# One result store moved ahead of GpSimd's closings of experts' rows, and two closings moved from GpSimd to SyncE

**Profile.** How to read it: one execution, slowest core, us unless ns; L and a number is a source line. 1 busy time by engine, 2 the same in 40 slices (tenths; PEclk the granted TensorE clock), 3 DMA queues, 4 the chain that set the end, 5 groups by cost and what they waited for, 6 DMA issues and landing times.

```text
span 707.2 us, 12963 instructions
## 1 busy us (share of the span) xinstructions
PE 680.8 (96%) x4002; PEld 523.3 (74%) x4002; DVE 434.8 (61%) x1049; ACT 404.9 (57%) x990; POOL 164.1 (23%) x229
## 2 busy tenths in 40 slices
PE   7899999999988999999999999999999999999895
PEld 5555555656568998988898898889889988864342
DVE  5766666666637666567656765676567656735222
ACT  3676666676746565656565656565656565542121
POOL 2867676767630000001000200020002000103111
PEclk9999999999999999999999999999999999999999
DMA  8455755553310000200020002000200010089170
GB/s 199 107 157 133 182 152 154 133 156 98 97 60 28 1 1 1 90 0 11 0 89 0 9 0 89 0 0 0 89 0 12 0 45 0 8 294 316 42 257 25
DMA packets 79375, 53.73 MB, mean 76 GB/s; under 512 B 61192, under 2 KB 64264, under 8 KB 79328
## 3 DMA queue, kind: packets, MB, share of 16 engines
q1 hardware_dynamic: 75792, 50.34, 23.8%
q0 software_dynamic: 2016, 1.99, 1.1%
q10 hardware_dynamic: 1520, 0.82, 0.5%
HBM read 41.18 MB, written 16.28 MB: 81 GB/s over the span
## 4 chain that ended last, share of the span: by engine, by line
PE 61%; DVE 5%; issue 2%; DMA 1%; ACT 0%; POOLq 0%; POOL 0%; DVEq 0%; ACTq 0%
PE hidden L940 9%; PE rows_out L953 9%; PE hidden L942 9%; PE rows_out L951 9%; PE hidden L941 9%; PE rows_out L952 9%; PE rows_out L1061 3%; PE hidden L1046 2%; PE turned_y L978 1%; DMA softplus_done<-x_sorted 1%; DVE log L1326 1%; DVE g L1327 1%; PE misc L987 1%; DVE series L1323 1%; PE misc L996 1%
## 5 line engine op out<-in xcount | busy, mean ns | idle before, releaser
L940 PE MATMUL hidden<-x_parts,w_in_high 128*128 (+1 forms) x384 | 132.6, 345 | 2.2 <-DVEq L1329 2.2
L1154 ACT ACTIVATE mag<-hidden 128x384 f32<-128x384 f32 x96 | 47.3, 493 | 150.9 <-PE hidden L942 150.7
L942 PE MATMUL hidden<-x_parts,w_in_low 128*128 (+1 forms) x384 | 129.4, 337 | 0.0
L941 PE MATMUL hidden<-x_parts,w_in_high 128*128 (+1 forms) x384 | 129.3, 337 | 0.0
L890 POOL DMA_INDIRECT x_sorted<-y,slot x18 | 20.5, 1137 | 416.5 <-DVE slot L1378 412.8
L953 PE MATMUL rows_out<-w_out_high,g_low 128*128 128x512 f32 x288 | 114.1, 396 | 0.0
L951 PE MATMUL rows_out<-w_out_high,g_high 128*128 128x512 f32 x288 | 113.6, 395 | 0.4 <-DVE g_low L1336 0.4
L952 PE MATMUL rows_out<-w_out_low,g_high 128*128 128x512 f32 x288 | 113.4, 394 | 0.0
L940 PEld LDWEIGHTS hidden<-x_parts,w_in_high 128*128 128x128 f32 x384 | 72.1, 188 | 10.4 <-DVEq L1329 3.8
L444 ACT ACTIVATE probs<-scores,neg_max 128x128 f32<-128x128 f32 (+3 forms) x128 | 67.1, 530 | 20.6 <-DVE neg_max L520 16.8
L266 POOL TENSOR_SCALAR probs<-probs,inverse 128x128 f32<-128x128 f32 (+3 forms) x128 | 65.6, 531 | 52.0 <-DVE inverse L541 52.0
(11 more groups left out here) (178 smaller groups left out, 1067.1 us busy)
## 6 DMA issues: line engine op xcount, KB each, us to landing
whole_w<-in_moe_w_dram SPq DMA_DIRECT2D x12, 1024.0 KB, 11.0
x_heads<-x_pair SPq DMA_DIRECT2D x16, 288.0 KB, 2.1
x_raw<-x_heads SPq DMA_DIRECT2D x6, 768.0 KB, 5.6
out_dram<-y SPq DMA_DIRECT2D x6, 768.0 KB, 4.1
q_nat<-in_q_dram SPq DMA_DIRECT2D x32, 128.0 KB, 2.7
v_nat<-in_v_dram SPq DMA_DIRECT2D x32, 128.0 KB, 2.4
stage<-in_moe_w_in_dram SPq DMA_DIRECT2D x8, 512.0 KB, 4.3
stage<-in_moe_w_out_dram SPq DMA_DIRECT2D x8, 512.0 KB, 3.6
```

The lines of the kernel that those rows point to most:

```text
L940: nc.tensor.matmul(o, win["high"][:, k, cols], high, start=(k == 0), stop=False)
L941: nc.tensor.matmul(o, win["high"][:, k, cols], low, start=False, stop=False)
L942: last = nc.tensor.matmul(o, win["low"][:, k, cols], high, start=False, stop=(k == K - 1))
```

**Timings so far.**

| what | value |
|---|---|
| time, median of 3 runs (range) | 710.13 us (709.37 to 711.04) |
| profiled execution: its time, its span | 708.8 us, 707.2 us |
| TensorE busy | 680.8 us, 96% of the span |
| VectorE busy | 434.8 us, 61% |
| ScalarE busy | 404.9 us, 57% |
| GpSimd busy | 164.1 us, 23% |
| chain that ended last: TensorE, VectorE, issue, DMA | 61%, 5%, 2%, 1% |

**Computes.**

```python
def _moe2_ref(x, w_skip, w_gate, w1, w2):
    do_compute = x @ w_skip > 0
    out = x.copy()
    xc = x[do_compute]
    logits = xc @ w_gate
    e_idx = np.argmax(logits, axis=1)
    ...                                   # gate_w: softmax of logits at e_idx
    for e in range(E):
        mask = e_idx == e
        h = np.maximum(xc[mask] @ w1[e], 0.0)
        y[mask] = gate_w[mask, None] * (h @ w2[e])
    out[do_compute] = xc + y

def reference(...):
    attn_out = _attn_ref(q, k, v)         # 4 x 8 heads, 576 positions, 64 values
    x = attn_out.transpose(0, 2, 1, 3).reshape(2304, 512)
    x = _moe_ref(x, w_in, w_out)          # softplus(x @ w_in) @ w_out, d_ff = 2048
    return _moe2_ref(x, w_skip, w_gate, w1, w2)
```

**Change tried.** GpSimd issues the store of the first result right behind its last scatter of sorted rows, then its closings, and only then waits for that store and frees the result buffer. It closes three experts instead of five, and SyncE closes five instead of three. The wait for a store is split off from its issue, into `stored`; the loop over early tiles begins at the second tile.

```diff
--- before
+++ after
@@ -762,7 +762,7 @@
                 queue.dma_start(x_sorted[bass.ds(entry(engine, FIRST_FREE, e, E * EACH - ROUND), ROUND), :], empty[:])\
                     .then_inc(s[closed], 16)
 
-        CLOSED_BY_POOL = 5
+        CLOSED_BY_POOL = 3
 
         block = late.enter_context(nc.Block())
 
@@ -897,8 +897,6 @@
                     pool.sem_inc(c["result_free"], 1)
                 sort(n)
 
-            close(pool, nc.gpsimd, range(E - CLOSED_BY_POOL, E), "closed_by_pool")
-
             def store_tile(g):
                 pool.wait_ge(c["result_ready"], g + AHEAD + 1)
                 pool.sem_inc(c["waited"], 1)
@@ -906,21 +904,30 @@
                     out=out, out_offset=bass.IndirectOffsetOnAxis(ap=result_to[:, 0:1], axis=0),
                     in_=result, in_offset=None, bounds_check=N - 1, oob_is_err=False)\
                     .then_inc(c["result_stored"], 16)
+
+            def stored(g):
                 pool.wait_ge(c["result_stored"], 16 * (g + 1))
                 pool.sem_inc(c["result_free"], 1)
 
             pool.wait_ge(s["tally_ready"], 1)
             pool.wait_ge(s["rows_stored"], 16 * (BLOCKS - 1))
             early_tiles = all_early(pool)
+
             with pool.If(early_tiles > 0):
-                with pool.Fori(0, early_tiles) as number:
+                store_tile(0)
+            close(pool, nc.gpsimd, range(E - CLOSED_BY_POOL, E), "closed_by_pool")
+            with pool.If(early_tiles > 0):
+                stored(0)
+                with pool.Fori(1, early_tiles) as number:
                     store_tile(number)
+                    stored(number)
             pool.wait_ge(s["tally_ready"], 3)
             pool.wait_ge(s["rows_stored"], 16 * BLOCKS)
             later_tiles = all_later(pool)
             with pool.If(later_tiles > 0):
                 with pool.Fori(0, later_tiles) as number:
                     store_tile(early_tiles + number)
+                    stored(early_tiles + number)
 
         @block.tensor
         def _(pe):
```

**After the run.** Change in run time: -0.41%.

The changed kernel took 706.75 us, the median of 7 executions (706.21 to 708.38), against 710.02 us for the kernel before in 7 (708.39 to 711.04). The ratio is 0.9959, with a 95% interval of 0.9946 to 0.9972: 2.0 to 3.8 us faster. The profiled execution took 706.7 us with a span of 705.1, 2.1 us less than that of the kernel before in either.

What follows compares the result with a forecast made beforehand. The prediction took TensorE's 3.00 us wait for the second result as the bound: about 2.5 us gained at the output product, about 2.1 us left after the later load, so 710.1 - 2.1 = 708.0 us, range 706.9 to 709.6.

Steps and rivals of the forecast that it cites:

- this wait: TensorE before the third early tile's output product: 3.00 us waiting for the second result sets the time.
- the store's new place: First store ahead of GpSimd's closings: buffer free near 653.3, about 2.5 us earlier.
- The start of the store: GpSimd's first store: starts near 647.75 + 1.2 = 648.95 and ends near 649.9.
- The closings: GpSimd's three closings behind the store: end near 652.7 with register work, the last about 0.8 us later than before.
- The way to the output product: Third early tile: buffer free near 653.3, TensorE's output product moves from 657.89 to about 655.4.
- The 2.5 us called the most that the change can give: Result buffer: free about 2.5 us earlier, the upper limit of the gain around the change.
- What is given back: Load, copy and turning of the first later rows: a later last closing leaves about 2.1 us of 2.5.
- the load's issue: SyncE's load of the first later rows: near 655.6, as GpSimd's last closing ends about 0.8 us later.
- The turning: TensorE's transpose of the first later rows: at 661.15 before, cannot start before about 659.0.
- 2.1 us: Whole kernel: the gain left after the turning reaches the end through the later tiles, 710.1 - 2.1 = 708.0 us.
- slower case: Closings behind the store slow or landing late: load 4 us later, turning near 662.5, kernel 711.6 us; slower's chance 0.07.

**Why the prediction was right in its direction and short in its size.**

**The main cause.** The kernel became faster because TensorE no longer stands 3.00 us, ahead of the third early tile's output product, for a result that VectorE could not write while the only result buffer waited for GpSimd's first store, which came behind GpSimd's closings (the writes of 64 empty rows behind each expert's rows). With that wait alone taken away, by a buffer of its own for the second result and nothing else changed, the kernel took 708.03 us against 710.29: 2.26 us of the 3.08 us that the whole change gave beside it. The prediction named this wait as what bounds the kernel, and that held.

**Which part of the change did it.** The prediction treated the store's new place as the source of the gain and the shared closings as an accompaniment. It is the other way round. With only the closings shared out, three on GpSimd and five on SyncE, the kernel took 706.61 us against 709.76, the whole gain (the changed kernel took 707.07 beside it). With only the store moved ahead it took 708.95 us, a ratio of 0.9988 (0.9971 to 1.0005). Two closings fewer ahead of the store bring the store itself 2.3 us forward, from 2.39 to 0.13 us behind the start of the third tile's hidden product, and cut TensorE's wait from 3.00 to 1.04 us. They bring GpSimd's last closing forward too, on which the load of the first later rows hangs. The moved store frees the buffer sooner still, but it stands ahead of the closings, and with five of them behind it SyncE waited 3.7 us for GpSimd and issued the load 1.3 us later than before.

**The start of the store.** The prediction added the 1.19 us of idle time that stood before the store to its new place and had it start at 648.95. It started at 647.94, with 0.30 us in between. A gap measured behind one instruction was carried to a place behind another: in the new order the value load, the branch and the wait stand behind a scatter that kept GpSimd busy for 0.97 us. That they were done in its shadow is argued from this order and the 0.30 us, and no run separates it.

**The closings.** Priced at 0.84 us each, the mean of five, they were to end at 652.7, 0.8 us later than before. They ended at 650.61, 1.3 us earlier. The rows showed it: the first three of the five had taken 1.66 us together in the kernel before, and the last two stood further apart. Here they took 1.76 us. This step had the wrong sign.

**The way to the output product.** The buffer was to come free at 653.3 and came free just before 651.73; the output product was to start at 655.4 and started at 654.57, with no wait left. The 2.5 us called the most that the change can give was too small a cap: the start moved by 3.3 us. The store took 2.62 us to land in the kernel before, and 3.6 us in the changed one, where three closings were issued while it ran. The Trainium skill, "DMA: Bandwidth & Descriptors", section "Anatomy of one DMA — SWDGE (gpsimd) path", gives about 2.0 us fixed plus the bytes at 436 GB/s for a transfer of this kind; for the 128 KB of a result that is 2.3 us, an estimate from that page. The trace of the kernel before agrees roughly, and that of the changed kernel is 1.3 us above it, and there the measurement decides.

**What is given back.** The prediction expected the load of the first later rows to become the limit, and it did. It put the load's issue at 655.6; it was 654.69, since both engines' closings had landed by 653.9. That is only 0.14 us earlier than before, though GpSimd's last closing was issued 1.35 us earlier (650.08 against 651.43): it took 3.8 us to land, against 2.6 before. The turning, TensorE's transpose of the loaded rows, was to start at 659.0 and started at 658.37 behind a wait of 1.35 us, 2.8 us earlier than before. From there the prediction carried its gain to the end unchanged, and 0.7 us more was lost. From the end of VectorE's copy of the rows to the next tile's hidden product there pass 3.71 us, of which TensorE idles 1.27 us, while its sequencer reads the table of later tiles in four reads, from 658.8 to 661.5. In the changed kernel, in the one with four closings on each engine and in the one with the second buffer this interval is 3.71 or 3.72 us each time, so the hidden product hangs on the copy. In the kernel before it was 5.50 us, and the copy was not the limit; there the same reads passed while TensorE still worked.

**The clock.** The prediction did not mention TensorE's clock. In the trace of the kernel before, the granted clock fell to 0.50 (1.2 GHz) about 1.5 us after the 3.00 us idle time had ended, stayed low for about three microseconds, and stretched the work from the output product to the next hidden product by 1.59 us against the same work at full clock (6.12 us against 4.53). Little of that was lost time: with the closings alone shared out this way took 5.74 us at clock 1.00, with 1.02 us idle ahead of the hidden product, so the low clock cost some 0.4 us in the profiled execution. In the changed kernel it stayed at 1.00 over this stretch. The Trainium skill, "TensorE: Matmul & The Clock Gate", "Part 1: The HAM clock gate", says that the throttled clock is the default state and activity releases it; the trace agrees, with 0.50 granted behind the standstill and 1.00 where the standstill is gone.

**Why 2.1 us and the traces' 2.04 us agree.** That is luck. The prediction had 2.5 us at the output product, where it was 3.3, and 0.4 us given back, where it was 1.2. Two steps had erred by nearly the same amount, one for the gain and one against it; the agreement does not bear out the terms. The prediction's slower case is also added up loosely: a turning at 662.5 would be 1.35 us later than before, and make 711.45 us and not 711.6.

**Why the medians gave more than the traces.** The medians gave 2.7 to 3.3 us, the traces 1.9 to 2.2 at the next hidden product. Of 55 executions of the kernel before 26 had a mean clock of 0.990 or less, and those took 710.4 us against 709.1 for the others. Of the changed kernel it was 1 of 28, and with the 3.00 us wait alone taken away, 0 of 12. So the low means go with the standstill. That kernel, too, gained more by its median (2.26 us) than by its trace (1.63 us). A likely reading is that in some executions of the kernel before the clock stays low for longer behind the standstill than in the profiled one; in the one trace of the kernel with the store alone moved ahead it was low for 6.8 us. But the mean clock also holds the start of the kernel, where the clock differs from execution to execution (0.89 to 1.00 over the first 30 us), and the one trace of the kernel before is of an execution with a mean clock of 0.993. Where the rest of the extra comes from is not shown.

**What stays open.** The second buffer leaves about 0.8 us to the changed kernel, and the intervals of the two overlap. The traces put it on the load, which issued 4.67 us behind the third tile's hidden product against 4.12, the closings of GpSimd landing later; but the trace of the kernel before has 4.08 with the same five closings, so single traces scatter by as much, and this share is argued more than shown. Four closings on each engine gave the same time as three and five within 0.2 us (707.21 and 707.07), so nothing is gained by giving SyncE's fifth closing to GpSimd. Whether the store's new place adds anything to the shared closings is not shown either: the kernel without it was 0.5 us faster, which is within the noise.

**What to carry to other kernels.**

When work queues on one engine, ask of each item what waits for it and count how many items stand ahead of it; taking items off the queue helps everything behind them, while moving one item ahead delays those that it passes. Carry an idle gap to a new place only with what it hid behind, and price a run of like instructions by the ones that stay, not by their mean. Where a wait on TensorE is removed, look for the next landing on the same path before booking the whole wait. Compare the granted clock behind the wait as well, and book it by a run at full clock on the same way: work that is stretched may hide other waits.

**What the runs showed of the hardware.**

A standstill of 3.00 us on TensorE, in a stretch that was otherwise busy, was followed by a granted clock of 0.50 that set in only 1.5 us after work had resumed, lasted about three microseconds and stretched the work by 1.59 us. With the store ahead alone, TensorE stood 0.21 us and, later, 2.23 us; the clock fell in the profiled execution while it still stood, some 0.4 us before the second of these ended, and stayed at 0.50 for 6.8 us (an output product took 3.68 us instead of 1.94). Idle times of 2.07 and then 1.27 us, with four closings on each engine, and of 1.35 and then 1.27 us, in the changed kernel, brought no fall. The first three closings behind a GpSimd scatter or store were issued in 1.66 to 1.79 us, and in the kernels that had a fourth or a fifth these came only after gaps of 0.62 to 0.97 us. In the changed kernel the landing of GpSimd's last closing took 3.8 us instead of 2.6, and that of the first store 3.6 us instead of 2.6; what slowed them was not tested.
